# Column means of the first weights: one matmul instead of three for two pieces, a matmul group moved, first loads reordered

## The edit

- SP: the load of chunk 0's `rk_t`, which ACT issued at the start, is issued by SP behind the decay (`w_t`), ahead of chunk 0's `rkv_n` and chunk 1's `rk_t`. Piece c1_0 is loaded ahead of chunk 3's `rkv_n`; piece in0 behind the loads of chunk 4.
- The first matmuls of PE read one column of ones, broadcast, and are four, not three; POOL sets that column first.
- The three matmuls of `means` 0 stand one by one between the steps of chunks 1 to 3 (`mean_part`).
- `means` 1 and 2 are one matmul each: ACT scales the piece by `g_ln` (three copies, `weigh`), DVE adds its three blocks (two additions, `weigh`), and the matmul with a matrix of 1/384 sums the rest, into `att_ps[1]`. They stand between the steps of `ffn1` and `mm2` 0 no longer waits for them. `centre` 1 and 2 become a plain subtraction; `centre` 0 stands earlier on DVE.
- The lists of the first unit are reordered. Those of the later units are as they were.

```diff
 PE_FIRST = [
-    ("scores", 0), ("by_token",), ("scores", 1), ("filler", 1), ("kv", 0), ("scores", 2), ("filler", 1), ("y", 0),
-    ("kv", 1), ("xt", 0), ("y", 1), ("scores", 3), ("kv", 2), ("y", 2), ("xt", 1), ("filler", 1), ("xt", 2),
-    ("kv", 3), ("y", 3), ("means", 0), ("xt", 3), ("scores", 4), ("head", 0), ("head", 1), ("head", 2), ("mm1", 2),
-    ("mm1", 3), ("mm1", 4), ("mm1", 5), ("y", 4), ("kv", 4), ("means", 1), ("scores", 5), ("means", 2), ("xt", 4),
-    ("mm1", 6), ("mm1", 7), ("mm2", 0), ("mm2", 1), ("mm2", 2), ("mm2", 3), ("mm2", 4), ("mm2", 5), ("mm2", 6, 7),
-    ("scores", 6), ("y", 5), ("ffn1", 0), ("ffn1", 1), ("ffn1", 2), ("xt", 5), ("ffn1", 3), ("ffn2", 0),
-    ("ffn2", 1), ("ffn1", 4), ("ffn2", 2), ("total", 0), ("ffn1", 5), ("ffn2", 3), ("ffn1", 6), ("ffn1", 7),
-    ("ffn2", 4), ("ffn2", 5), ("ffn1", 8), ("ffn2", 6), ("total", 1), ("ffn2", 7), ("ffn1", 9), ("y", 6),
-    ("kv", 6), ("ffn1", 10), ("ffn2", 8), ("ffn1", 11), ("xt", 6), ("ffn2", 9), ("ffn2", 10, 11)]
+    ("scores", 0), ("by_token",), ("scores", 1), ("filler", 2), ("kv", 0), ("scores", 2), ("filler", 1), ("y", 0),
+    ("kv", 1), ("xt", 0), ("y", 1), ("mean_part", 0), ("scores", 3), ("kv", 2), ("y", 2), ("mean_part", 1),
+    ("xt", 1), ("xt", 2), ("mean_part", 2), ("kv", 3), ("y", 3), ("xt", 3), ("scores", 4), ("head", 0),
+    ("head", 1), ("head", 2), ("mm1", 2), ("mm1", 3), ("mm1", 4), ("mm1", 5), ("y", 4), ("kv", 4), ("xt", 4),
+    ("mm1", 6), ("mm1", 7), ("mm2", 0), ("mm2", 1), ("mm2", 2), ("scores", 5), ("mm2", 3), ("mm2", 4), ("mm2", 5),
+    ("mm2", 6, 7), ("y", 5), ("ffn1", 0), ("means", 1), ("ffn1", 1), ("ffn1", 2), ("xt", 5), ("means", 2),
+    ("ffn1", 3), ("ffn2", 0), ("ffn2", 1), ("ffn1", 4), ("ffn2", 2), ("total", 0), ("scores", 6), ("ffn1", 5),
+    ("ffn2", 3), ("ffn1", 6), ("ffn1", 7), ("ffn2", 4), ("ffn2", 5), ("ffn1", 8), ("ffn2", 6), ("total", 1),
+    ("ffn2", 7), ("ffn1", 9), ("y", 6), ("kv", 6), ("ffn1", 10), ("ffn2", 8), ("ffn1", 11), ("xt", 6), ("ffn2", 9),
+    ("ffn2", 10, 11)]
...
 ACT_FIRST = [
-    ("powers",), ("powkt",), ("cv", 0), ("state",), ("gains",), ("decay", 1), ("xh", 0), ("cv", 1), ("decay", 2),
-    ("cv", 2), ("xh", 1), ("w_hi", 0), ("cv", 3), ("decay", 3), ("xh", 2), ("xh", 3), ("w_hi", 1), ("relu", 0),
-    ("relu", 1), ("relu", 2), ("sig", 0), ("relu", 3), ("w_hi", 2), ("mean", 0), ("sig", 1), ("hi", 0), ("sig", 2),
-    ("hi", 1), ("decay", 4), ("relu", 4), ("mean", 1), ("hi", 2), ("relu", 5), ("sig", 3), ("sig", 4), ("table",),
-    ("sig", 5), ("mean", 2), ("w_hi", 3), ("hi", 3), ("hi", 4), ("relu", 6), ("xh", 4), ("relu", 7), ("sig", 6),
-    ("hi", 5), ("sig", 7), ("hi", 6), ("hi", 7), ("w_hi", 4), ("x2_hi", 0), ("x2_hi", 1), ("w_hi", 5),
-    ("x2_hi", 2), ("fhi", 0), ("x2", 0), ("x2", 1), ("fhi", 1), ("fhi", 2), ("x2", 2), ("w_hi", 6), ("fhi", 3),
-    ("sum_hi", 0), ("xh", 5), ("fhi", 4), ("fhi", 5), ("w_hi", 7), ("w_hi", 8), ("w_hi", 9), ("square", 0),
...
+    ("powers",), ("powkt",), ("state",), ("cv", 0), ("gains",), ("decay", 1), ("xh", 0), ("cv", 1),
+    ("decay", 2), ("cv", 2), ("decay", 3), ("xh", 1), ("xh", 2), ("cv", 3), ("w_hi", 0), ("decay", 4), ("mean", 0),
+    ("xh", 3), ("w_hi", 1), ("relu", 0), ("relu", 1), ("relu", 2), ("relu", 3), ("sig", 0), ("sig", 1),
+    ("w_hi", 2), ("sig", 2), ("sig", 3), ("hi", 0), ("hi", 1), ("relu", 4), ("relu", 5), ("hi", 2), ("w_hi", 3),
+    ("weigh", 1), ("sig", 4), ("hi", 3), ("sig", 5), ("hi", 4), ("w_hi", 4), ("hi", 5), ("relu", 6), ("relu", 7),
+    ("sig", 6), ("sig", 7), ("xh", 4), ("hi", 6), ("hi", 7), ("weigh", 2), ("w_hi", 5), ("x2_hi", 0), ("x2_hi", 1),
+    ("x2_hi", 2), ("fhi", 0), ("table",), ("x2", 0), ("mean", 1), ("fhi", 1), ("fhi", 2), ("x2", 1), ("x2", 2), ("w_hi", 6),
+    ("mean", 2), ("fhi", 3), ("xh", 5), ("sum_hi", 0), ("w_hi", 7), ("fhi", 4), ("fhi", 5), ("w_hi", 8),
+    ("fhi", 6), ("square", 0), ("w_hi", 9), ("square", 1), ("fhi", 7), ("square", 2), ("sum_hi", 1), ("fhi", 8),
...
 DVE_FIRST = [
-    ("scale", 0), ("scale", 1), ("masked", 0, 0), ("masked", 0, 1), ("dots", 0), ("masked", 1, 0), ("scale", 2),
-    ("masked", 1, 1), ("dots", 1), ("x_sum", 0), ("masked", 2, 0), ("scale", 3), ("state", 1), ("x_low", 0),
-    ("masked", 2, 1), ("dots", 2), ("x_sum", 1), ("state", 2), ("masked", 3, 0), ("masked", 3, 1), ("x_sum", 2),
-    ("x_low", 1), ("dots", 3), ("w_low", 0, 0), ("scale", 4), ("x_sum", 3), ("state", 3), ("x_low", 2),
-    ("w_low", 0, 1), ("x_low", 3), ("dots", 4), ("masked", 4, 0), ("w_low", 1), ("masked", 4, 1), ("conv", 0),
-    ("conv", 1), ("gated", 0), ("conv", 2), ("scale", 5), ("gated", 1), ("conv", 3), ("low", 0), ("state", 4),
-    ("x_sum", 4), ("w_low", 2), ("gated", 2), ("low", 1), ("conv", 4), ("low", 2), ("conv", 5), ("gated", 3),
-    ("gated", 4), ("centre", 0), ("w_low", 3), ("gated", 5), ("low", 3), ("conv", 6), ("low", 4), ("gated", 6),
-    ("conv", 7), ("low", 5), ("gated", 7), ("low", 6), ("low", 7), ("scale", 6), ("dots", 5), ("masked", 5, 0),
-    ("x2_low", 0), ("masked", 5, 1), ("x_low", 4), ("x2_low", 1), ("w_low", 4), ("x2_low", 2), ("w_low", 5),
-    ("dots", 6), ("masked", 6, 0), ("flow", 0), ("x_sum", 5), ("flow", 1), ("centre", 1), ("flow", 2),
-    ("w_low", 6), ("x_low", 5), ("flow", 3), ("centre", 2), ("sum_low", 0), ("off_mean", 0), ("flow", 4),
-    ("flow", 5), ("off_mean", 1), ("w_low", 7), ("masked", 6, 1), ("off_mean", 2), ("w_low", 8), ("flow", 6),
-    ("flow", 7), ("sum_low", 1), ("w_low", 9), ("variance",), ("flow", 8), ("flow", 9), ("x_sum", 6), ("flow", 10),
...
+    ("scale", 0), ("scale", 1), ("masked", 0, 0), ("dots", 0), ("masked", 0, 1), ("scale", 2), ("masked", 1, 0),
+    ("masked", 1, 1), ("dots", 1), ("x_sum", 0), ("scale", 3), ("masked", 2, 0), ("x_low", 0), ("masked", 2, 1),
+    ("state", 1), ("dots", 2), ("x_sum", 1), ("masked", 3, 0), ("state", 2), ("masked", 3, 1), ("x_sum", 2),
+    ("dots", 3), ("scale", 4), ("x_low", 1), ("x_low", 2), ("state", 3), ("dots", 4), ("x_sum", 3),
+    ("w_low", 0, 0), ("w_low", 0, 1), ("masked", 4, 0), ("x_low", 3), ("masked", 4, 1), ("centre", 0),
+    ("w_low", 1), ("conv", 0), ("conv", 1), ("conv", 2), ("conv", 3), ("gated", 0), ("gated", 1), ("gated", 2),
+    ("low", 0), ("x_sum", 4), ("low", 1), ("state", 4), ("gated", 3), ("conv", 4), ("w_low", 2), ("low", 2),
+    ("conv", 5), ("gated", 4), ("scale", 5), ("gated", 5), ("w_low", 3), ("low", 3), ("low", 4), ("conv", 6),
+    ("conv", 7), ("low", 5), ("gated", 6), ("gated", 7), ("low", 6), ("low", 7), ("masked", 5, 0), ("x_low", 4),
+    ("masked", 5, 1), ("dots", 5), ("w_low", 4), ("x2_low", 0), ("x2_low", 1), ("x2_low", 2), ("weigh", 1),
+    ("weigh", 2), ("flow", 0), ("w_low", 5), ("x_sum", 5), ("flow", 1), ("centre", 1), ("flow", 2), ("w_low", 6),
+    ("x_low", 5), ("sum_low", 0), ("flow", 3), ("scale", 6), ("off_mean", 0), ("off_mean", 1), ("w_low", 7),
+    ("flow", 4), ("flow", 5), ("masked", 6, 0), ("centre", 2), ("scale", 7), ("off_mean", 2), ("w_low", 8),
+    ("flow", 6), ("masked", 6, 1), ("dots", 6), ("flow", 7), ("sum_low", 1), ("flow", 8), ("w_low", 9),
+    ("variance",), ("flow", 9), ("dots", 7), ("x_sum", 6), ("flow", 10), ("newton",), ("flow", 11), ("scaled", 0),
+    ("x_low", 6), ("scaled", 1), ("result", 0), ("state", 6), ("result", 1), ("scaled", 2), ("result", 2)]
...
 SP_FIRST = [
-    ("small", "w"), ("load_t", 1), ("load_n", 0), ("small", "const"), ("small", "u"), ("load_t", 2), ("load_n", 1),
-    ("load_n", 2), ("small", "g"), ("load_t", 3), ("load_n", 3), ("load_w", "in0"), ("load_w", "c1_0"),
-    ("loads", 4), ("small", "cw"), ("load_w", "in1"), ("loads", 5), ("load_w", "out0"), ("load_w", "out1"),
-    ("load_w", "c1_1"), ("load_w", "c1_2"), ("load_w", "c2_0"), ("load_w", "c2_1"), ("loads", 6),
-    ("load_w", "c2_2"), ("loads", 7), ("loads", 8), ("results", 0), ("results", 1), ("results", 2)]
+    ("small", "w"), ("load_t", 0), ("load_n", 0), ("load_t", 1), ("small", "const"), ("small", "u"), ("load_t", 2),
+    ("load_n", 1), ("small", "g"), ("load_t", 3), ("load_n", 2), ("load_w", "c1_0"), ("load_n", 3), ("loads", 4),
+    ("load_w", "in0"), ("loads", 5), ("load_w", "in1"), ("small", "cw"), ("load_w", "out0"), ("load_w", "out1"),
+    ("load_w", "c1_1"), ("loads", 6), ("load_w", "c1_2"), ("load_w", "c2_0"), ("load_w", "c2_1"), ("loads", 7),
+    ("load_w", "c2_2"), ("loads", 8), ("results", 0), ("results", 1), ("results", 2)]
...
         col_mean = [at(f"col_mean{j}", [P, 512], f32, w_hi_place + 4 * PIECE_AT[f"c1_{j}"]) for j in range(3)]
+        g_sum = [None] + [at(f"g_sum{j}", [P, 512], f32, w_hi_place + 4 * (PIECE_AT[f"c1_{j}"] + 512)) for j in (1, 2)]
+        part_all = at("part_all", [P, P], f32, w_hi_place + 4 * (PIECE_AT["c1_2"] + 1024))
         xt_hi = [at(f"xt_hi{i}", [P, KT, WIDTH + 2], f32r) for i in range(2)]
...
             mm = nc.tensor.matmul
+            at_work = {"scores": 0, "means": 0}
             def split_product(ps, lh, ll, rh, rl, start, stop):
...
```

(103 more changed lines are left out.)

## The program it belongs to

```python
for t in range(S):                                     # per batch and head
    y[:, :, t] = einsum(r_t, state + u * k_t v_t)      # 'bhd,bhde->bhe'
    state = w[None, :, :, None] * state + einsum('bhd,bhe->bhde', kt, vt)
h = np.maximum(x @ w_in, 0.0)                          # x = y, by token
conv_out = sum(conv_w[k] * hp[:, k:k + S, :] for k in range(3))
x = (h / (1 + exp(-conv_out))) @ w_out
mu = x.mean(-1, keepdims=True); var = ((x - mu) ** 2).mean(-1, keepdims=True)
xn = (x - mu) / np.sqrt(var + 1e-06) * g_ln
out = x + np.maximum(xn @ w_ch1, 0.0) @ w_ch2
```

## Where the time went without the edit

| | us |
|---|---|
| median of 3 runs (lowest, highest) | 624.92 (624.3, 627.39) |
| the profiled execution: its time, its span | 624.62, 621.4 |
| PE busy, PE weight load busy | 613.8 (99%), 558.0 |
| DVE, ACT, POOL busy | 408.7 (66%), 284.1 (46%), 134.0 (22%) |

### Its profile

How to read it: one execution, slowest core, us unless ns; L and a number is a source line. 1 busy time by engine, 2 the same in 40 slices (tenths; PEclk the granted TensorE clock), 3 DMA queues, 4 the chain that set the end, 5 groups by cost and what they waited for, 6 DMA issues and landing times.

```text
span 621.4 us, 11011 instructions
## 1 busy us (share of the span) xinstructions
PE 613.8 (99%) x4446; PEld 558.0 (90%) x4446; DVE 408.7 (66%) x658; ACT 284.1 (46%) x569; POOL 134.0 (22%) x143
## 2 busy tenths in 40 slices
PE   8999999999999999999999999999999999999997
PEld 4788999999999999999999999999999999999996
DVE  6899977687464886555875638864558755386344
ACT  4876554365323563334653235643336532465330
POOL 6620206102242103341022421023310222000110
PEclk9999999999999999999999999999999999999999
DMA  8972110320202222021202022220211000010001
GB/s 267 333 311 95 31 39 9 105 66 3 69 16 82 83 69 69 1 69 45 64 6 69 13 86 83 68 70 0 70 44 53 16 2 1 1 44 2 0 1 43
DMA packets 11761, 38.79 MB, mean 62 GB/s; under 512 B 1728, under 2 KB 4672, under 8 KB 11712
## 3 DMA queue, kind: packets, MB, share of 16 engines
q1 hardware_dynamic: 11584, 37.65, 18.5%
q10 hardware_dynamic: 128, 0.46, 0.2%
HBM read 33.38 MB, written 4.72 MB: 61 GB/s over the span
## 4 chain that ended last, share of the span: by engine, by line
PE 96%; DVE 1%; DMA 1%; issue 1%; POOL 0%; SPq 0%; ACT 0%; DVEq 0%
PE hid L411 14%; PE acc L411 13%; PE acc L413 13%; PE acc L412 13%; PE hid L412 13%; PE hid L413 13%; PE att_ps L425 4%; PE att_ps L465 3%; PE att_ps L460 2%; PE att_ps L472 1%; PE acc L587 1%; PE att_ps L439 1%; DMA raw_n<-rkv_n 1%; PE hid L514 1%; PE att_ps L570 0%
## 5 line engine op out<-in xcount | busy, mean ns | idle before, releaser
L411 PE MATMUL acc<-ring_hi,w_hi 128*128 128x440 f32 (+1 forms) x420 | 152.1, 362 | 0.0
L413 PE MATMUL acc<-ring_hi,w_lo 128*128 128x440 f32 (+1 forms) x420 | 151.7, 361 | 0.0
L412 PE MATMUL acc<-ring_lo,w_hi 128*128 128x440 f32 (+1 forms) x420 | 151.4, 361 | 0.0
L924 DVE SCALAR_TENSOR_TENSOR ring_lo<-hid,ring_hi 128x440 fp32r<-128x440 f32 (+1 forms) x84 | 50.8, 611 | 72.5 <-ACT ring_hi L674 72.3
L674 ACT ACTIVATE ring_hi<-hid 128x440 fp32r<-128x440 f32 (+1 forms) x84 | 44.3, 534 | 113.6 <-PE hid L413 113.6
L411 PE MATMUL hid<-x_hi,w_hi 128*128 128x440 f32 (+1 forms) x252 | 93.3, 370 | 0.1
L412 PE MATMUL hid<-x_lo,w_hi 128*128 128x440 f32 (+1 forms) x252 | 91.6, 363 | 0.0
L413 PE MATMUL hid<-x_hi,w_lo 128*128 128x440 f32 (+1 forms) x252 | 91.2, 362 | 0.0
L413 PEld LDWEIGHTS acc<-ring_hi,w_lo 128*128 128x128 f32 x420 | 78.8, 188 | 5.0
L412 PEld LDWEIGHTS acc<-ring_lo,w_hi 128*128 128x128 f32 x420 | 78.8, 188 | 4.9
L411 PEld LDWEIGHTS acc<-ring_hi,w_hi 128*128 128x128 f32 x420 | 78.8, 188 | 4.8
(11 more groups left out here) (141 smaller groups left out, 963.5 us busy)
## 6 DMA issues: line engine op xcount, KB each, us to landing
raw_n<-rkv_n SPq DMA_DIRECT2D x22, 576.0 KB, 4.4
rk<-rk_t SPq DMA_DIRECT2D x21, 448.0 KB, 3.6
w_raw<-weights SPq DMA_DIRECT2D x10, 768.0 KB, 14.0
out<-x SPq DMA_DIRECT2D x18, 220.0 KB, 2.1
first_raw_n<-rkv_n SPq DMA_DIRECT2D x2, 576.0 KB, 10.6
first_rk<-rk_t SPq DMA_DIRECT2D x2, 448.0 KB, 9.3
out<-x SPq DMA_DIRECT2D x3, 218.0 KB, 2.0
rk<-rk_t ACTq DMA_DIRECT2D x1, 448.0 KB, 4.3
```

The source lines that it names most:

```text
L411: mm(ps, lh, rh, start=start, stop=False)
L412: mm(ps, lh, rl, start=False, stop=False)
L413: return mm(ps, ll, rh, start=False, stop=stop)
L924: stt(ring_lo[:, tile % RING, 0:n], hid[f % 2][:, 0:n], 0.0, f32_of(ring_hi[:, tile % RING, 0:n]), ALU.max, ALU.subtract).then_inc(dve_fl, 1)
```

## Timing with the edit

New time over old: 0.9969, so close to no change.

| | before | after |
|---|---|---|
| median of 20 runs each, side by side (lowest, highest), us | 625.77 (624.04, 627.68) | 623.82 (622.32, 626.13) |
| ratio of the times, 95% interval | | 0.9969, 0.9956 to 0.9983 |
| profiled execution: time, span, us | 624.62, 621.4 | 625.75, 623.4 |

The account below looks back on a forecast made before the run. The prediction took DVE as nearly the limit up to `low` 7 and PE behind it. A gain of 4 to 4.5 us less 1.9 us gave 2.1 to 2.6 us off: 622.3 us, between 620.0 and 624.8.

Parts of the forecast that it names:

- a matter of loads: Start of the kernel: chunk 0's load has 448 KB less ahead of it, estimated to let DVE start 1 us earlier.
- The 5.5 us of removed matmuls: Ahead of `mm2` 0, where DVE is nearly the limit: two groups of means matmuls, about 5.5 us of PE work, go.
- The new 1.9 us: Behind `mm2` 0, where PE is the limit: two single matmuls of the means add 1.9 us.
- `low` 7 comes 4 to 4.5 us earlier: First unit, DVE: fewer waits, an earlier start and reordered steps bring the end of `low` 7 forward by 4 to 4.5 us.
- 1.7 us of waits between 40 and 60 us: DVE's waits in the two stages from 40 to 60 us, 0.8 and 0.9 us, which it could gain.
- 1 us at the start: DVE waited 2.6 us for the decay, POOL until 8.18 us for chunk 0's load; an estimated 1 us gained there.
- 1 to 1.5 us up to 40 us: Steps up to 40 us: reordering them was estimated to gain another 1 to 1.5 us.
- The additions of `weigh`: On DVE, behind `low` 7: these additions should hide and so add no time.
- 2.1 to 2.6 us off: Whole kernel: the gain of 4 to 4.5 us at `low` 7, less 1.9 us of new matmuls.

## Looking back

### Why the prediction held, and what it had missed

The main cause of the gain, and its largest single part: a fourth matmul of ones at the start keeps TensorE at its upper clock more often. In the kernel before, 60 of 95 executions had a mean clock below 0.998, with spans of 624.35 us in the mean instead of 621.83 us; in the kernel after, 6 of 28 had. The kernel before with only that fourth matmul added had 1 of 10, and its mean span fell by 1.37 us, from 623.42 to 622.05 us. The kernel after with three of them had 7 of 9, and took 626.09 us, against 626.48 us for the kernel before beside it. The prediction did not have this term: it called the start a matter of loads. No execution of the kernel before with a lower clock was profiled, so that its clock falls at the start is concluded from what the fourth matmul does, not seen.

The prediction point by point, each of its steps first and then what the runs say:

- The 5.5 us of removed matmuls lay ahead of `mm2` 0, where DVE is nearly the limit. Right for the kernel before: with 3.7 us of them left out at the old place its span fell by 1.27 us, and `mm2` 0 waited 1.5 us for a copy instead. For the kernel after it is half right: 3.7 us of matmuls put back there cost 2.4 us, since a late `mm2` holds up ACT (2.32 us) and through it DVE (1.58 us), so PE is almost level with DVE. DVE is a limit: 1.3 us of additions ahead of `low` 7 cost 1.6 us.
- The new 1.9 us stands behind `low` 7, where PE is the limit. Right: four more matmuls there, about 3.7 us, cost 3.65 us, and the span behind `low` 7 grew by 1.7 us with the two new ones.
- `low` 7 comes 4 to 4.5 us earlier. This term was mis-sized: it is 2.24 us at full clock (62.96 against 65.20 us). Its own parts, 1.7 us of waits between 40 and 60 us, 1 us at the start and 1 to 1.5 us up to 40 us, add up to 3.7 to 4.2 us, which less 1.9 us is 1.8 to 2.3 us off and not 2.1 to 2.6. The part that failed outright is the 1 us at the start: decay and chunk 0 do land 1.0 and 1.3 us earlier, but chunk 1's `rk_t` and `u` now lie behind and are waited for, and `dots` 0, DVE's first step behind POOL's work on chunk 0, starts at 10.72 us as before (10.67 us). With the loads back in the old order and the four matmuls kept the kernel took 623.79 us, the same as the kernel after. The waits from 40 us on gave 1.2 us, not all of the 1.7 us; the reordered steps gave 1.2 us between 20 and 40 us, as estimated. 2.24 less the 1.7 us behind `low` 7 leaves 0.5 us; the mean spans at full clock differ by 0.55 us. Which of the moved steps gave the 1.2 us was not tried.
- The additions of `weigh` are behind `low` 7 and should hide. Nothing contradicts it: PE waits for none of them. They were not tried alone.

So the gain came out near the forecast in part by luck. (The forecast of 622.3 us was taken from 624.92 us, three runs of the kernel before; twenty gave 625.77 us.) The predicted 2.1 to 2.6 us off and the measured 1.95 us agree because a term that was too large, the schedule (0.55 us), and one that was missing, the clock (1.27 us of the difference between the means), stood in for one another. A third part, 0.64 us of the difference between the means, lies outside the span: 2.29 us there in the kernel after, 2.93 us in the kernel before, 2.1 us where only matmuls had been taken from the kernel before, 3.28 us where one had been added. Single executions lie mostly at 2.0 to 2.5 us or at 2.9 to 3.8 us, and 32 of 95 of the kernel before are of the first kind, 23 of 28 of the kernel after. What makes it differ stays open; no run here was made for it.

### What to carry to other kernels

Before a profile is compared with another, compare the granted clock of the two executions, and of as many others as there are: here the profiles ordered the kernels wrongly (621.4 us before, 623.4 us after), and one of them had a stretch at half clock. A cheap matmul in idle time at the start can be worth more than a schedule: one filled about 1 us ahead of the first real work and was worth 1.4 us of mean span, while the whole schedule was worth 0.55 us at full clock. And where two engines are level, work taken from one of them is worth only what the other can follow.

### What was not expected of the hardware

- A short hole costs a long stretch of slow clock. PE idle from 7.8 to 9.0 us in one execution was followed by a clock of 0.50 from 11.4 to 14.7 us, in another kernel (idle from 7.8 to 9.4 us) from 10.1 to 16.9 us; the first kernel with a hole of 0.2 us there kept 1.00. The length of one hole does not decide it: with four matmuls put back later in the kernel, PE was idle for 1.35 us at that place and kept 1.00. Whether an execution falls is partly chance: the kernel before had a lower clock in 60 of 95.
- More speed at the very start may bring on the fall; two executions of one kernel show it side by side. The same eight instructions on the ones took 5.50 us in the execution that fell and 6.66 us in the one that did not, and the time that they saved became idle time of PE ahead of a load. The granted clock reads 1.00 over these first microseconds in all profiles, although the first six such instructions took 5.49 us in the kernel before, about 0.9 us each, and later ones of that size at full clock take 0.5 us; so the mean clock of an execution leaves the slow start out.
- POOL's additions of 128x512 float32 more than double DVE's time: a scalar_tensor_tensor of 128x440 took 1.59 us instead of 0.68 us and a tensor_tensor 1.71 us instead of 0.61 us, although POOL worked on other tiles. Both ended 0.48 us after the addition of POOL beside them. The Trainium skill, "GPSIMD Engine Reference", section "1. Specifications", says that POOL shares its SBUF interfaces with VectorE, with contention for DVE instructions that have two SBUF inputs; these two have, and the rows agree.
- At full clock the kernel with the old start and three matmuls of ones was no slower (620.65 us in 2 executions) than the kernel after (621.28 us in 22), and with the old order of loads and four matmuls it took 621.08 us in 5, so no gain of the quicker first load is seen even where the clock held.
